# A second attention pair begun inside the first pair's chain, the gate fold moved, and the weight splits spread over the first tile

**Trace summary.** The page is one execution under the profiler, slowest core; times in us unless marked ns, Lnnn a source line. Parts: engine busy times, 40 slices in busy tenths (PEclk is TensorE's granted clock), DMA queues, the critical chain, the costliest instruction groups (busy, mean ns, idle before and its releaser), DMA issues.

```text
span 1126.9 us, 28304 instructions
## 1 busy us (share of the span) xinstructions
PE 1036.1 (92%) x11853; PEld 961.7 (85%) x11853; DVE 720.0 (64%) x1429; ACT 479.3 (43%) x705; POOL 154.4 (14%) x140
## 2 busy tenths in 40 slices
PE   3397899799999999999999799999999999999995
PEld 3395688588888988988889799999999999999994
DVE  4757646655755754842356577677767677677774
ACT  2431233332532442432327335454656465555653
POOL 0000000011002001002121411211121211211121
PEclk7589799799999999999999899999999999999998
DMA  9041032024024004111561874523335432824221
GB/s 358 39 126 45 2 105 67 1 83 128 22 76 148 9 24 128 44 38 46 204 201 46 272 220 99 165 48 80 111 50 162 111 79 56 267 43 145 51 44 21
DMA packets 51099, 111.63 MB, mean 99 GB/s; under 512 B 4545, under 2 KB 36801, under 8 KB 49473
## 3 DMA queue, kind: packets, MB, share of 16 engines
q1 hardware_dynamic: 38928, 87.94, 23.5%
q0 software_dynamic: 10992, 20.70, 9.4%
q10 hardware_dynamic: 1088, 1.65, 0.5%
HBM read 146.83 MB, written 29.51 MB: 156 GB/s over the span
## 4 chain that ended last, share of the span: by engine, by line
PE 80%; DVE 9%; ACT 4%; DMA 3%; issue 2%; SPq 1%; POOLq 0%; DVEq 0%; ACTq 0%
PE ps L1497 35%; PE ps L1651 18%; PE ps L1543 7%; DMA w1s<-in_we 2%; PE ps L1356 2%; PE ps L1439 2%; DVE prod L905 2%; PE ps L1383 2%; DVE x L908 2%; PE ps L1463 2%; PE ps L1449 2%; PE ps L1368 2%; PE ps L1458 2%; PE ps L1405 1%; PE ps L1556 1%
## 5 line engine op out<-in xcount | busy, mean ns | idle before, releaser
L1497 PE MATMUL ps<-xr,wr_in 128*128 128x512 f32 x972 | 246.4, 408 | 11.1 <-DVE xr L950 5.3
L1651 PE MATMUL ps<-w2r,hbT 128*128 128x384 f32 x1320 | 242.0, 341 | 9.2 <-DVE hbT L1167 9.2
L1651 PEld LDWEIGHTS ps<-w2r,hbT 128*128 128x128 f32 x1320 | 231.9, 191 | 11.5 <-DVE hbT L1167 10.1
L1497 PEld LDWEIGHTS ps<-xr,wr_in 128*128 128x128 f32 x972 | 184.7, 194 | 54.1 <-DVE xr L950 5.8
L1497 PE MATMUL ps<-xbT,w1r 128*128 128x256 f32 x1728 | 211.0, 283 | 0.0
L1497 PEld LDWEIGHTS ps<-xbT,w1r 128*128 128x128 f32 x1728 | 210.1, 192 | 0.0
L585 POOL DMA_INDIRECT out_rows<-yb,idx x55 | 90.8, 1650 | 397.8 <-DVE yb L1185 309.9
L996 DVE TENSOR_TENSOR w1r<-w1s,w1r 128x768 fp32r<-128x768 f32 x128 | 121.3, 956 | 23.7 <-ACT w1r L717 21.4
L733 ACT ACTIVATE hbT<-ps 128x512 fp32r<-128x512 f32 x96 | 57.3, 597 | 163.6 <-PE ps L1497 163.5
L717 ACT CAST w1r<-w1s 128x768 fp32r<-128x768 f32 x128 | 105.0, 827 | 43.5 <-DMA w1s<-in_we 43.5
L996 DVE TENSOR_TENSOR w2r<-w2s,w2r 128x768 fp32r<-128x768 f32 x128 | 113.8, 950 | 0.6 <-ACT w2r L721 0.6
(11 more groups left out here) (196 smaller groups left out, 1127.6 us busy)
## 6 DMA issues: line engine op xcount, KB each, us to landing
w1s<-in_we SPq DMA_DIRECT2D x32, 1536.0 KB
w2s<-in_we SPq DMA_DIRECT2D x32, 1536.0 KB
kq_s<-in_kq SPq DMA_DIRECT2D x12, 1024.0 KB, 4.8
xb<-rows SPq DMA_DIRECT2D x25, 402.0 KB
kv_s<-in_kv SPq DMA_DIRECT2D x24, 384.0 KB, 3.4
k_early<-in_kq SPq DMA_DIRECT2D x12, 512.0 KB, 3.8
out_rows<-padrow SPq DMA_DIRECT2D x13, 384.0 KB, 4.1
w_in<-in_w SPq DMA_DIRECT2D x3, 1152.0 KB, 13.7
```

The lines of the kernel that those rows point to most:

```text
L1497: mm = pe.matmul(dst, w, m, start=(n == 0), stop=(n == len(todo) - 1))
L1651: mm = pe.matmul(ps[:, 6 + h, 0:MD], hbT[:, a, f, h * P:h * P + P], w2r[par][:, b, f], start=(f == 0 and n == 0), stop=(f == FT2 - 1 and n ...
```

**Starting point.**

- median of 3 runs: 1133.77 us (1129.9 to 1143.46)
- profiled execution: 1128.97 us, span 1126.9 us
- TensorE, PE, busy: 1036.1 us, 92% of the span
- VectorE, DVE, busy: 720.0 us, 64%
- ScalarE, ACT, busy: 479.3 us, 43%
- mean granted TensorE clock: 0.955
- chain that ended last: PE 80%, DVE 9%, ACT 4%, DMA 3%, issue 2%
- on that chain, loads of expert weights `w1s`: 2%
- one base operation on DVE (L905, L908), mean: 340 and 343 ns, 186 of each
- expert output products (L1651) idle before, ended by DVE `hbT` L1167: 9.2 us in all

**Reference program.**

```python
# attention: batch 4, heads 8, sequence 768, head size 48
k_n = k / (np.linalg.norm(k, axis=-1, keepdims=True) + 1e-06)
for t in range(S):
    y[:, :, t] = np.einsum('bhd,bhde->bhe', q[:, :, t], state)
    v_old = np.einsum('bhde,bhd->bhe', state, kt)
    state = state + bt[:, :, :, None] * np.einsum('bhd,bhe->bhde', kt, vt - v_old)
# dense: 3072 tokens, 384 -> 768 -> 384
h = np.maximum(np.maximum(x @ w1, x @ w2), x @ w3)
x = h @ w_out
# experts: 8, 384 -> 1024 -> 384
noisy_logits = x @ w_gate + np.log1p(np.exp(x @ w_noise)) * noise
top2 = np.argpartition(-noisy_logits, 2, axis=1)[:, :2]
# ... softmax of the two logits gives top2_w
out[mask] += top2_w[mask, k, None] * (np.maximum(x[mask] @ w1[e], 0.0) @ w2[e])
```

**Change tried.** Gram, norms and 20 of the 31 base steps of the second pair go into the first chain: Grams 2 and 3 stand behind Grams 0 and 1 on TensorE, in other PSUM banks. The gate fold goes behind them. The copies of the off-diagonal blocks become a function of their own, called after the diagonals of both chunks. The splits of the input weights' blocks 2 to 5 and of the output weights move from before tile 0 into it, the attention work placed in tiles 0 and 1 starts one and two positions earlier, and the third pair's base does 28 steps instead of 16 while tile 0 runs.

```diff
@@ -337,10 +340,15 @@
 
         def gram_banks(c):
 
-            return H_BANKS if 1 <= c <= 3 else E_BANKS
+            return {1: H_BANKS, 2: H_BANKS, 3: D_BANKS}.get(c, E_BANKS)
+
+        def pT_banks(c):
+
+            return H_BANKS if c < 2 else E_BANKS
 
         PRODUCTS, SLOT = 3 * FT, 3 * FT + SUB
-        START = {0: 8, 1: 3}
+        START = {0: 7, 1: 1}
+        FIRST_BASE = 20
 
         def place(t, name):
 
@@ -355,7 +363,7 @@
         def base_done(n, t, i):
 
             low, first = place(n - 1, "low"), place(n - 2, "gram1") + 4
-            early = {1: 0, 2: 16}.get(n, 28)
+            early = FIRST_BASE if n == 1 else 28
             if t == n - 1:
                 return early + (Q - 1 - early) * min(i + 1, low) // low
             return 0 if i < first else early * (i - first + 1) // (SLOT - first)
@@ -382,17 +390,15 @@
             load_late(0)
             load_v(0)
             load_k(0)
-            for n, w in enumerate((w1, w2, w3)):
-                sp.dma_start(w_in[:, n], w.rearrange("(k p) f -> p k f", p=P)).then_inc(s_w, 16)
-            sp.dma_start(w_gn[:, :, 0:E], w_gate.rearrange("(k p) e -> p k e", p=P)).then_inc(s_noise, 16)
-            sp.dma_start(w_gn[:, :, E:2 * E], w_noise.rearrange("(k p) e -> p k e", p=P)).then_inc(s_noise, 16)
-            sp.dma_start(w_oT[:], w_out_t.rearrange("(k p) f -> p k f", p=P)).then_inc(s_wT, 16)
-            sp.dma_start(w_o[:, :, 0:MD], w_out.rearrange("(f p) d -> p f d", p=P)).then_inc(s_w, 16)
-            sp.dma_start(noise_s[:], noise).then_inc(s_noise, 16)
-            load_late(1)
+            for f in range(0, FT, 2):
+                sp.dma_start(w_in[:, f:f + 2], w_blocks[:, f:f + 2]).then_inc(s_w, 16)
             for c in range(2):
                 sp.wait_ge(p_gram, c + 1)
                 load_early(c + 2)
+            sp.dma_start(w_oT[:], w_out_t.rearrange("(k p) f -> p k f", p=P)).then_inc(s_wT, 16)
+            sp.dma_start(w_o[:, :, 0:MD], w_out.rearrange("(f p) d -> p f d", p=P)).then_inc(s_wol, 16)
+            sp.dma_start(w_gn[:], w_gate_noise).then_inc(s_noise, 16)
+            sp.dma_start(noise_s[:], noise).then_inc(s_noise, 16)
 
             for cp in range(CP):
                 c = 2 * cp
@@ -400,6 +406,10 @@
                     if c + 4 + n < C:
                         sp.wait_ge(p_gram, c + 3 + n)
                         load_early(c + 4 + n)
+                if cp == 0:
+                    sp.wait_ge(p_corner, 1)
+                    sp.wait_ge(s_solve, 1)
+                    load_late(1)
                 for n in range(2):
                     if c + n + 1 < C:
                         sp.wait_ge(p_u, c + n + 1)
@@ -483,8 +493,8 @@
             sp.wait_ge(s_w2r, 4)
             load_w2(1)
             prefetch_x(0, 0, False)
+            prefetch_w(0)
             store_padding()
-            prefetch_w(0)
             sp.wait_ge(s_tab, 2)
             sp.wait_ge(s_pad, 16 * E)
             sp.wait_ge(s_scat, 16 * 2 * SUB * T)
@@ -589,20 +599,27 @@
 
         @block.scalar
         def _(act):
-            def blocks_of(c):
+            def diagonals_of(c):
 
                 cols = slice(c % 2 * PAIRS, c % 2 * PAIRS + PAIRS)
                 gram = both_banks(gram_banks(c), L).rearrange("p g (a t) -> p g a t", t=L)
                 act.wait_ge(p_gram, c + 1)
-                if c >= 2:
+                if c >= 4:
                     act.wait_ge(p_corner, c // 2)
-                nc.scalar.copy(by_bank_pair(diag[:, cols]), gram[:, :, :, 0:Q])
-                nc.scalar.copy(by_bank_pair(off[:, cols]), gram[:, :, :, Q:L]).then_inc(s_blk, 1)
+                nc.scalar.copy(by_bank_pair(diag[:, cols]), gram[:, :, :, 0:Q]).then_inc(s_blk, 1)
+                if c >= 4:
+                    off_diagonals_of(c)
                 act.wait_ge(s_blk, c + 1)
                 for h_ in range(2):
                     rows = slice(h_ * L + Q, h_ * L + L)
                     last = nc.scalar.copy(by_bank_pair(diag[rows, cols]), gram[rows, :, :, Q:L])
                 last.then_inc(s_diag, 1)
+
+            def off_diagonals_of(c):
+
+                cols = slice(c % 2 * PAIRS, c % 2 * PAIRS + PAIRS)
+                gram = both_banks(gram_banks(c), L).rearrange("p g (a t) -> p g a t", t=L)
+                nc.scalar.copy(by_bank_pair(off[:, cols]), gram[:, :, :, Q:L]).then_inc(s_off, 1)
 
             def roots(cp):
                 act.wait_ge(s_gb, cp + 1)
...
                                    ).then_inc(s_xh, 1)
 
             def weights_high():
-                act.wait_ge(s_w, 64)
+                act.wait_ge(s_w, 48)
                 for f in range(FT):
                     cols = slice(f * P, f * P + P)
                     for n in range(3):
-                        last = nc.scalar.copy(wr_in[:, 0, n, :, cols], w_in[:, n, :, cols])
+                        last = nc.scalar.copy(wr_in[:, 0, n, :, cols], w_in[:, f, n])
                     last.then_inc(s_winh, 1)
 
             def out_weights_high():
                 act.wait_ge(p_fold, 1)
-                nc.scalar.copy(w_o[:, :, MD:WIDE], ps[:, 0, 0:FT * 2 * E].rearrange("p (f e) -> p f e", f=FT)
+                act.wait_ge(s_wol, 16)
+                nc.scalar.copy(w_o[:, :, MD:WIDE], ps[:, E_BANKS, 0:FT * 2 * E].rearrange("p (f e) -> p f e", f=FT)
                                ).then_inc(s_fold, 1)
                 act.wait_ge(s_fold, 1)
                 nc.scalar.copy(wr_o[:, 0], w_o[:]).then_inc(s_woh, 1)
@@ -686,7 +704,11 @@
                 act.wait_ge(s_h2, t * FT + f + 1)
                 if t:
                     act.wait_ge(p_x2, t * SUB)
-                nc.scalar.copy(hT[:, 0, f], h[:, f % 2]).then_inc(s_hh, 1)
+                elif f < FT - 1:
+                    act.wait_ge(s_win, min(f + 3, FT))
+                else:
+                    act.wait_ge(s_wo, 1)
+                nc.scalar.copy(hT[:, f, 0], h[:, f % 2]).then_inc(s_hh, 1)
 
             def rows_out(t, s_):
                 if s_ == 0 and t:
...
                                ).then_inc(s_gh, 2)
 
             act.wait_ge(s_half, 8)
-            blocks_of(0)
-            blocks_of(1)
+            nc.scalar.activation(eg[:, 0:1], low_rows[:], ACT.Sqrt)
+            diagonals_of(0)
+            diagonals_of(1)
+            off_diagonals_of(0)
+            off_diagonals_of(1)
             roots(0)
+            diagonals_of(2)
+            diagonals_of(3)
             weights_high()
+            out_weights_high()
             low_times_inverse(0)
             solve_diagonals(0)
+            off_diagonals_of(2)
+            off_diagonals_of(3)
+            roots(1)
             corner(0)
-            blocks_of(2)
             u_out(0)
-            blocks_of(3)
             y_out(0)
-            roots(1)
             u_out(1)
-            out_weights_high()
             y_out(1)
             x_high(0)
             for t in range(T):
...
                     half_h(j, 1)
                     split_w1(j + 1, 1 - par, 2)
                     split_w1(j + 1, 1 - par, 3)
+                elif isinstance(j, int):
+                    for n in range(4):
+                        full_h(j, n)
+                    for n in range(4):
+                        split_w1(j + 1, 1 - par, n)
                 else:
                     for n in range(4):
                         full_h(j, n)
...
@@ -1190,35 +1222,34 @@
                 nc.vector.memset(low_rows[rows], float(g % 2 == 0)).then_inc(s_half, 1)
                 nc.vector.memset(high_rows[rows], float(g % 2 == 1)).then_inc(s_half, 1)
             nc.vector.memset(state[0][:], 0.0).then_inc(s_state, 1)
-            rows_of(0)
-            norms(0)
-            norm_columns(0)
             dve.wait_ge(s_const, N_CONST)
             for h_ in range(2):
                 rows = slice(h_ * L, h_ * L + L)
                 nc.vector.tensor_copy(after_row[rows], upper[rows, rows]).then_inc(s_half, 1)
             dve.wait_ge(s_half, 10)
             nc.vector.memset(before[:], 0.0).then_inc(s_place, 1)
+            rows_of(0)
+            norms(0)
             base(0, 0, Q - 1)
             columns_of(0)
+            norm_columns(0)
             scaled_v(0)
             r_out(0)
+            rows_of(1)
             weights_low(0)
+            norms(1)
             pT_out(0)
-            weights_low(1)
+            base(1, 0, 6)
             state_out(0)
+            base(1, 6, 10)
             scaled_v(1)
-            rows_of(1)
             r_out(1)
             pT_out(1)
-            norms(1)
             norm_columns(1)
-            weights_low(2)
+            base(1, 10, 15)
             state_out(1)
-            weights_low(3)
-            weights_low(4)
-            weights_low(5)
-            split(wr_o[:, 0], wr_o[:, 1], w_o[:], s_woh, 1, s_wo)
+            weights_low(1)
+            base(1, 15, FIRST_BASE)
             x_low(0)
             for t in range(T):
                 cp = t + 1
@@ -1235,6 +1266,10 @@
```

(89 more changed lines are left out.)

5 lines of the change are left out of this document (2 added, 3 removed).

**Outcome.** Faster: a run takes 3.6% less time than it did.

The changed kernel takes 1094.41 us, the median of 4 runs (1093.54 to 1095.45), beside 1133.74 us before (4 runs, 1129.9 to 1143.46). The ratio is 0.9641 with a 95% interval of 0.958 to 0.9702. The forecast was 1105 us, with a range of 1090 to 1119 us.

What follows compares the result with a forecast made beforehand. Bound by dependent VectorE and TensorE work into tile 0, then by TensorE; gains of 12 us before the first product, 12 less 2 in tile 0, 3 in tile 1 and 4 in experts sum to 29 us: 1105 us, range 1090 to 1119.

Steps and rivals of the forecast that it cites:

- First product 12 us earlier: Before tile 0: 16.4 us of links and perhaps 3 us at the start leave the chain, against added base steps; 12 us gained.
- VectorE hides half of the 14 us of base steps: First chain: 20 base steps of the second pair, some 14 us, about half hidden in VectorE's waits for TensorE.
- Tile 0: 12 us, less 2 for the moved product: Tile 0, VectorE-limited: eight products before the second pair's inverse need about 18 us, not 32; one product moves behind.
- Tile 1: 3 us: Tile 1: its base is nearly done early, which may give 3 us.
- Experts: 4 us: Expert blocks: the experts' loads and the order of their ReLU work give 4 us.
- The way to a slower end: Base steps and spread splits collide on VectorE with first-chain links and tile 0's maxima; little won, later copies make 1140 us.

**Why the prediction was right.**

In what follows the first product is the first input product of tile 0, and a pair's low product is the first link from its inverse to TensorE. The main cause of the gain, 39 us between the medians and 33.7 us between the traces, is that VectorE's work was moved out of the places where TensorE stood waiting for it. With the second pair's 20 base steps taken out of the first chain, and nothing else changed, the kernel took 1111.9 us instead of 1094.4 us; with the weight splits put back ahead of tile 0 alone, 1102.2 us; with the third pair's base put back from 28 steps to 16 in tile 0 alone, 1098.7 us. That is 17.5, 7.8 and 4.3 us. Of the 17.5 us some 4.5 us come from a granted clock that fell to 0.50 before the first product, which it also did in two kernels that kept the steps; the steps themselves show in tile 0, where the stretch up to the second pair's low product took 37.4 us instead of 22.0 us.

The forecast was 29 us, with the right direction and a time inside its range. That the sum came near is partly luck: the first product was put 3.4 us too early and tile 1 was put 6.7 us too low. The terms were sized as follows.

- **First product 12 us earlier.** It came 8.6 us earlier (92.99 to 84.37 us), 1.9 us of it by the earlier start where I had said 3. The forecast took 16.4 us of links out of the chain at their measured lengths. The two Grams' 5.5 us gave only 2.4 us up to the end of the first state product. The clock rose at 58 to 59 us in both kernels, so that the products behind the removed Gram now run at half clock (3.61 and 2.77 us, where they took 2.48 and 1.85 us), and a 0.81 us copy on ScalarE that the other Gram had covered stands open. The fold's 4.1 us gave 3.0 us up to the second state product, where an issue gap of 1.56 us opened. At the end of the chain 6.8 us of splits gave 1.4 us, since TensorE's own outputs and transposes then came last. The step that failed is pricing removed links by their length, as though what follows kept its own.
- **VectorE hides half of the 14 us of base steps.** It hides nearly all: without them, and corrected for the clock in that execution, the first chain was some 0.3 us shorter. This is an estimate from one trace.
- **Tile 0: 12 us, less 2 for the moved product.** The size is right, 11.8 us, or 9.5 us when the product that moved behind (2.27 us) is counted against it, but the working does not give it: from 32 to 18 us are 14 us and not 12. TensorE needed 22.0 us for the stretch where I had said 18, from 33.8 us where I had said 32, for nine products stand in it (81 matmuls, 20.3 us busy) where I had counted eight. The splits put in there cost nothing: the stretch took 21.97 us without them.
- **Tile 1: 3 us.** The most undersized term. From the second pair's low product to the fourth's the gain is 9.7 us, or 12 us with the same product counted. Before, TensorE idled 5.77 us for the third pair's inverse, and then did its low product at half clock; in all it was idle 11.0 us in that stage at a clock of 0.94, now 4.7 us at 0.98. Putting the third pair's base back from 28 to 16 steps costs 4.3 us at the end, and 7.2 us where tile 1's attention work starts at position 3 (1098.5 against 1091.3 us, in one group of runs). The earlier position is not a cause by itself: put back alone, the kernel took 1091.3 us. With both put back the stage took 171.5 us in its trace against 163.8 us, so 7.7 of the 9.7 us came back; the rest has no run of its own.
- **Experts: 4 us.** 3.9 us in the traces, from the first expert product to the sixth block. With both of the change's orders put back, of ReLU work and weight splits and of weight loads and padding stores, the stage took 104.9 us. It took 92.0 us with the new ReLU order and the padding stored first, as before the change, and 93.6 to 99.0 us in ten traces with both new orders. So the new ReLU order is the gain here, and loading weights before the padding costs some 2 to 7 us beside it: the fourth block's weights then land 51.6 to 55.7 us after the stage began, against 49.8 us. Only one trace stands behind the 104.9 us and one behind the 92.0 us.
- **The way to a slower end**, collision on VectorE, is not seen. VectorE was busy 33.72 of the 40.12 us before the first product, and the steps fitted.

The expected 29 us became 33.7 us between the traces and 39.3 us between the medians; 5.6 us of that is spread between executions, which no run explains. In a later group of runs the same two kernels were 34.5 us apart.

The lowest median of that group is the changed kernel with the padding stored before the third block's weights: 1089.46 us, a ratio to before of 0.9646 (0.9608 to 0.9685), beside 0.9697 (0.9656 to 0.9737) of the changed kernel in the same group. The intervals overlap, so that it is faster than the changed kernel is likely and not shown.

**What to carry to other kernels.**

Ask of each piece of helper-engine work which stretch has that engine idle while the bottleneck engine is held by something else. Here 14 us of dependent steps cost some 0.3 us in one stretch and saved 15 us in the next. A link taken out of a chain at half clock gives back less than its length, because the links behind it move into the slow time. When two orders are changed together, measure all four combinations in one group: here the gain of one hid that the other had turned into a cost of some 2 to 7 us. And take a stage that waits for transfers from several traces: the same expert code took 93.6 to 99.0 us.

**What the runs showed of the hardware.**

- **The same code, two clocks.** Between 72 and 92 us the instructions and their order are the same in the changed kernel, in the one with the alternating ReLU order and in the one with both expert orders put back. Two executions of the first held a granted clock of 1.00 from 60 to 84 us; the two others had fallen to 0.50 by 76 us, behind an issue gap of 1.4 and 1.5 us on TensorE that the changed kernel's two had too (1.56 and 1.25 us), and took 43.9 and 44.1 us instead of 40.1 us from low product to first input product. The windows of the one with the alternating ReLU order, and below them those of the changed kernel run again:

```profile
72.00:76.00 4.00, 3.60 (x102) 3.60 (x104) 3.29 (x7) 0.35 (x1) 0.00 (x0) 0.71 0.58 121
76.00:80.00 4.00, 4.00 (x80) 4.00 (x79) 3.76 (x10) 0.00 (x0) 0.00 (x0) 0.50 0.22 84
```

```profile
72.00:76.00 4.00, 2.45 (x90) 2.33 (x92) 3.49 (x9) 0.80 (x1) 0.00 (x0) 1.00 0.38 99
76.00:80.00 4.00, 3.47 (x120) 3.34 (x116) 3.86 (x9) 0.48 (x1) 0.00 (x0) 1.00 0.37 105
```

  A difference of under 4 us between two kernels can be this alone. Three executions that fell there, the one without base steps among them, had their first low product at 43.61 to 43.66 us; the changed kernel's two had it at 44.25 and 44.80 us. That this decides it is not shown: in the kernel with tile 1's attention work put back to position 3 it was at 43.77 us and the clock was 1.00 until 80 us, in the one with four unread products it was at 43.54 us and the clock was 1.00 until 80 us, and in the one with seven it was at 44.74 us and the clock was 0.50 from 72 to 76 us. In the Trainium skill, the page "TensorE: Matmul & The Clock Gate", in Part 1 on the clock gate, calls the number of products that run at the low clock at a kernel's start "run-variable" for one and the same kernel. These rows show the same in the middle of a kernel, with 3.8 us as its price here.

- **Busy is not enough to hold the clock.** In the kernel with four unread 128x512 products before the first low product the clock was 1.00 up to 44 us, and it fell to 0.50 by 52 us while TensorE was busy 2.88 and 4.00 of two stretches of 4 us with 32x32 and 48x64 products. In the Trainium skill, the page "TensorE: Matmul & The Clock Gate", in Part 1 on the clock gate, says that the gate follows how busy the array has been recently. The profile's busy share and the clock part company in these rows, and no run here separates the size of the products from the short gaps among them.

- **Issue gaps of 1.2 to 1.8 us.** TensorE stood twice in the first chain (70.61 and 78.98 us) with nothing that the profile names but issue. The second gap was 1.7 us before the change too; the first was 0.1 us before, 1.2 to 1.6 us in the runs that keep the gate fold ahead of the first low product, and absent with the fold put back behind the second chunk's solve. What sets them was not tried.
